# Row-half transposes into two banks, and a loop written out, in a fused attention and expert kernel

### What is the reference?

```python
# q, k, v: (4, 8, 576, 64); w_phi: (64, 128); all float32
def phi(x):
    proj = np.einsum('bhsd,df->bhsf', x, w_phi)
    proj = proj - np.max(np.abs(proj), axis=-1, keepdims=True)
    return np.concatenate([np.exp(proj), np.exp(-proj)], axis=-1)
q_p, k_p = phi(q), phi(k)
kv = np.einsum('bhsf,bhsd->bhfd', k_p, v)
z = np.sum(k_p, axis=2)
x = einsum('bhsf,bhfd->bhsd', q_p, kv) / (einsum('bhsf,bhf->bhs', q_p, z)[..., None] + 1e-06)
# x becomes (4, 576, 512); then a causal convolution of 5 taps along s, per channel,
gate = sigmoid(conv(x, conv_w))
x = (gate * (x @ w_val)) @ w_out
# then one of 8 experts for each token: the argmax of the logits, or the expert of the
# token before where the local gate says so
h = np.maximum(x[b, s] @ w1[e], 0.0)
out[b, s] = p[e] * (h @ w2[e])
```

### What does the change do?

Each transpose of 128 rows by 128 columns, which had the whole slab as its stationary and a 128 by 128 identity as its moving operand, becomes two. Half h takes rows 64h to 64h + 63 of the slab, with a 64 by 64 piece of the identity as its moving operand, and writes 64 columns of bank h. All eight q slabs now fill both banks at once, and so do the five x slabs and the mixed q slab; there are two groups and two signals in a step where there were four. ScalarE reads the same elements: q's exponentials by bank, x and the mixed slab from both banks with one instruction each (two for the mixed x). The hardware loop over pairs 1 to 8 is replaced by eight written-out steps on every engine.

```diff
@@ -59,9 +59,10 @@
     SLABS = G + 1
     KVW = D + 1
     VW = MIX * KVW + 2 * KVW
-    TURNS = 4
+    TURNS = 2
     PROJ = 3
     HALO = TAPS - 1
+    QMIX = (FULL + 1) * HALF
     LG = 3
     LGW = 32
     SEG = S + HALO
@@ -214,7 +215,8 @@
 
     ctx = ExitStack()
     with ctx:
-        turn_ps = [ctx.enter_context(nc.psum_tensor(f"turn{i}", [P, 512], F32)) for i in range(2)]
+        turn2 = ctx.enter_context(nc.psum_tensor("turn2", [P, 2, 512], F32))
+        turn_ps = [turn2[:, i, :] for i in range(2)]
         pair_ps = ctx.enter_context(nc.psum_tensor("pair_ps", [P, 2, 512], F32))
         mix_ps = ctx.enter_context(nc.psum_tensor("mix_ps", [P, 512], F32))
         num_ps = ctx.enter_context(nc.psum_tensor("num_ps", [P, 2, 512], F32))
...
@@ -619,43 +620,36 @@
 
         @block.tensor
         def _(pe):
-            def number_of(n, j):
-
-                return n.times(TURNS, j - 1) if n.k or not isinstance(n.loop, int) else min(j, 2)
-
-            def bank_free(number):
-
-                if not (isinstance(number, int) and number < 2):
-                    pe.wait_ge(turn_read, number - 1)
-
-            def turn_q(n, j):
-
-                bank = turn_ps[j]
+            def banks_free(n, group):
+
+                if not (isinstance(n.loop, int) and n.k == 0 and group == 0):
+                    pe.wait_ge(turn_read, n.times(TURNS, group))
+
+            def turn_halves(src, at):
+
+                for h in range(2):
+                    rows = slice(h * HALF, (h + 1) * HALF)
+                    ins = nc.tensor.transpose(turn2[:, h, at:at + HALF], src[rows], ident[rows, rows])
+                return ins
+
+            def turn_q(n):
+
                 pe.wait_ge(shifted_ok, n.times(PROJ, 3))
-                bank_free(number_of(n, j))
-                for s in range(FULL):
-                    ins = nc.tensor.transpose(bank[:, s * P:(s + 1) * P], shifted[:, SLABS + 1 + j * FULL + s, :], ident[:])
+                banks_free(n, 0)
+                for s in range(MIX):
+                    ins = turn_halves(shifted[:, SLABS + 1 + s, :], s * HALF)
                 ins.then_inc(turned, 1)
 
-            def turn_x(n, number, bank):
+            def turn_x(n):
 
                 pe.wait_ge(normed, n.times(1, 1))
-                bank_free(number)
-                for s in range(FULL):
-                    ins = nc.tensor.transpose(bank[:, s * P:(s + 1) * P], xo[:, s * P:(s + 1) * P], ident[:])
-                ins.then_inc(turned, 1)
-
-            def turn_x_mixed(bank):
-                return nc.tensor.transpose(bank[:, P:2 * P], xo[:, FULL * P:(FULL + 1) * P], ident[:])
-
-            def turn_mixed(n, first):
-
-                bank = turn_ps[1]
-                pe.wait_ge(turn_read, 2) if first else bank_free(number_of(n, 3))
-                ins = nc.tensor.transpose(bank[:, 0:P], shifted[:, SLABS + mixed_at(n), :], ident[:])
-                if not first:
-                    ins = turn_x_mixed(bank)
-                ins.then_inc(turned, 1)
+                for s in range(FULL + 1):
+                    ins = turn_halves(xo[:, s * P:(s + 1) * P], s * HALF)
+                return ins
+
+            def turn_mixed(n):
+
+                return turn_halves(shifted[:, SLABS + mixed_at(n), :], QMIX)
 
             def product(dst, x, w, first, last):
 
...
@@ -735,17 +729,17 @@
                 first = isinstance(n.loop, int) and n.k == 0
                 if left >= 1:
                     project_k(n + 1)
-                for j in range(2):
-                    turn_q(n, j)
+                turn_q(n)
                 for f in range(2):
                     sum_kv(n, f)
                 if first:
                     make_wog()
                 if left >= 1:
                     project_q(n + 1)
+                banks_free(n, 1)
                 if not first:
-                    turn_x(n + (-1), number_of(n, 2), turn_ps[0])
-                turn_mixed(n, first)
+                    turn_x(n + (-1))
+                turn_mixed(n).then_inc(turned, 1)
                 if left >= 2:
                     project_mixed(n + 2)
                 if first:
@@ -782,9 +776,6 @@
             pe.wait_ge(consts_made, CONSTS)
 
             step(Step(0, 0), PAIRS)
-            with pe.Fori(0, LOOPS) as g:
-                for j in range(4):
-                    step(Step(g, 1 + j), PAIRS)
             for n in last_pairs():
                 step(n, PAIRS - 1 - n.k)
 
@@ -807,9 +798,8 @@
                 for i in range(2 * CT):
                     val(b, i)
                     if b == 0 and i == 1:
-                        turn_x(Step(0, PAIRS - 1), ALL_TURNS - 2, turn_ps[0])
-                        bank_free(ALL_TURNS - 1)
-                        turn_x_mixed(turn_ps[1]).then_inc(turned, 1)
+                        banks_free(Step(0, PAIRS), 0)
+                        turn_x(Step(0, PAIRS - 1)).then_inc(turned, 1)
             pe.wait_ge(gated_ok, B * 2 * CT)
 
 
@@ -1003,14 +993,17 @@
 
         @block.scalar
         def _(act):
-            def number_of(n, j):
-                return n.times(TURNS, j - 1) if n.k or not isinstance(n.loop, int) else min(j, 2)
-
-            def exp_q(n, j):
-                at, w = (j * FULL, FULL) if j < 2 else (MIX, 1)
+            def exp_q(n):
+                for h in range(2):
+                    for f, sign in ((0, 1.0), (1, -1.0)):
+                        ins = nc.scalar.activation(q_phi[:, f, 0:MIX, h * HALF:(h + 1) * HALF],
+                                                   turn2[:, h, :].rearrange("p (s x) -> p s x", x=HALF), ACT.Exp, scale=sign)
+                return ins
+
+            def exp_q_mixed(n):
                 for f, sign in ((0, 1.0), (1, -1.0)):
-                    ins = nc.scalar.activation(q_phi[:, f, at:at + w, :].rearrange("p s x -> p (s x)"),
-                                               turn_ps[min(j, 1)][:, 0:w * P], ACT.Exp, scale=sign)
+                    ins = nc.scalar.activation(q_phi[:, f, MIX, :].rearrange("p (h x) -> p h x", h=2),
+                                               turn2[:, :, QMIX:QMIX + HALF], ACT.Exp, scale=sign)
                 return ins
 
             def read_kv(n):
@@ -1024,12 +1017,13 @@
                 return x_t[rows, c, bass.ds(b, 1), HALO + at:HALO + at + w].rearrange("p b s -> p (b s)")
 
             def read_x(n):
-                return nc.scalar.copy(x_into(n, slice(0, P), 0, FULL * P), turn_ps[0][:, 0:FULL * P])
+                return nc.scalar.copy(x_into(n, slice(0, P), 0, FULL * P).rearrange("p (s h x) -> p h s x", h=2, x=HALF),
+                                      turn2[:, :, 0:FULL * HALF].rearrange("p h (s x) -> p h s x", x=HALF))
 
             def read_x_mixed(n):
                 for h in range(2):
                     rows = slice(h * HALF, (h + 1) * HALF)
-                    ins = nc.scalar.copy(x_into(n, rows, FULL * P, HALF), turn_ps[1][rows, P + h * HALF:P + (h + 1) * HALF])
+                    ins = nc.scalar.copy(x_into(n, rows, FULL * P, HALF), turn2[rows, h, FULL * HALF:(FULL + 1) * HALF])
                 return ins
 
             def exp_k(n):
@@ -1041,21 +1035,17 @@
 
             def step(n, last=False):
                 first = isinstance(n.loop, int) and n.k == 0
-                for j in range(2):
-                    act.wait_ge(turned, number_of(n, j) + 1)
-                    exp_q(n, j).then_inc(turn_read, 1)
+                act.wait_ge(turned, n.times(TURNS, 1))
+                exp_q(n).then_inc(turn_read, 1)
                 read_kv(n)
                 if first:
                     act.wait_ge(wog_made, 1)
                     nc.scalar.copy(wogt[:], num_ps[:, 0, 0:P]).then_inc(wog_ok, 1)
+                act.wait_ge(turned, n.times(TURNS, 2))
                 if not first:
-                    act.wait_ge(turned, number_of(n, 2) + 1)
-                    read_x(n + (-1)).then_inc(turn_read, 1)
-                act.wait_ge(turned, number_of(n, 3) + 1)
-                ins = exp_q(n, 2)
-                if not first:
-                    ins = read_x_mixed(n + (-1))
-                ins.then_inc(turn_read, 1)
+                    read_x(n + (-1))
+                    read_x_mixed(n + (-1))
+                exp_q_mixed(n).then_inc(turn_read, 1)
                 if first:
                     act.wait_ge(wog_made, 2)
                     nc.scalar.copy(wog[:].rearrange("p c e -> p (c e)"), num_ps[:, 1, 0:P]).then_inc(wog_ok, 1)
...
@@ -1212,11 +1198,11 @@
                 dve.wait_ge(maxed, number)
                 if j == 0 and not start:
                     dve.wait_ge(k_phi_ok, n.times(2, -2))
-                    dve.wait_ge(turned, n.times(TURNS, 3 - 2 * TURNS))
+                    dve.wait_ge(turned, n.times(TURNS, 2 - 2 * TURNS))
                 if j == 1 and not (start and n.k == 0):
                     dve.wait_ge(k_phi_ok, n.times(2))
                 if j == 2 and not (start and n.k == 0):
```

(20 more changed lines are left out.)

### What did one profiled run look like?

How to read it: one execution, slowest core, us unless ns; L and a number is a source line. 1 busy time by engine, 2 the same in 40 slices (tenths; PEclk the granted TensorE clock), 3 DMA queues, 4 the chain that set the end, 5 groups by cost and what they waited for, 6 DMA issues and landing times. The chain is left out here.

```text
span 528.5 us, 13344 instructions
## 1 busy us (share of the span) xinstructions
PE 509.0 (96%) x5386; PEld 431.4 (82%) x5386; DVE 304.2 (58%) x492; ACT 262.1 (50%) x450; POOL 220.2 (42%) x224
## 2 busy tenths in 40 slices
PE   6998999999999999999998999999999999999993
PEld 5897999999999998678886777888887777888872
DVE  5686878889887654386515657522375568522231
ACT  3565676676785331553625556322555557422330
POOL 3079999999999950437610011001101102100001
PEclk9999999999999999999999999999999999999998
DMA  8465474655500000007579398211382876111101
GB/s 290 143 226 189 138 233 149 211 182 151 190 32 1 1 1 0 1 1 241 219 249 340 107 338 317 89 40 40 101 296 53 346 287 257 41 40 41 54 24 44
DMA packets 31351, 75.34 MB, mean 143 GB/s; under 512 B 4159, under 2 KB 4415, under 8 KB 31296
## 3 DMA queue, kind: packets, MB, share of 16 engines
q1 hardware_dynamic: 25600, 60.37, 33.9%
q0 software_dynamic: 3104, 9.46, 4.6%
q10 hardware_dynamic: 2592, 4.74, 3.1%
HBM read 57.46 MB, written 17.55 MB: 142 GB/s over the span
## 5 line engine op out<-in xcount | busy, mean ns | idle before, releaser
L568 POOL TENSOR_TENSOR gate<-gate,tap 128x576 f32<-128x576 f32 x64 | 93.2, 1456 | 5.3
L612 POOL DMA_INDIRECT out_rows<-o_sb,meta_cur x18 | 18.6, 1034 | 151.9 <-DVE o_sb L1450 151.9
L1437 DVE TENSOR_TENSOR h_t<-pair_ps,h_t 128x512 fp32r<-128x512 f32 x36 | 24.9, 690 | 88.4 <-ACT h_t L1177 88.4
L662 PE MATMUL turn<-wts,h_t 128*128 128x512 f32 x144 | 60.0, 417 | 0.7 <-issue 0.7
L662 PE MATMUL num_ps<-wts,y_t 128*128 128x512 f32 x144 | 59.5, 413 | 1.1 <-PEq L999 1.1
L663 PE MATMUL turn<-wts,h_t 128*128 128x512 f32 x144 | 57.0, 396 | 0.0
L663 PE MATMUL num_ps<-wts,y_t 128*128 128x512 f32 x144 | 56.9, 395 | 0.0
L664 PE MATMUL turn<-wts,h_t 128*128 128x512 f32 x144 | 56.8, 395 | 0.0
L664 PE MATMUL num_ps<-wts,y_t 128*128 128x512 f32 x144 | 56.8, 395 | 0.0
L1211 DVE TENSOR_REDUCE absmax<-pair_ps 128x8 f32<-128x1024 f32 x31 | 38.0, 1225 | 28.9 <-PE pair_ps L671 28.8
L1169 ACT ACTIVATE h_sb<-num_ps 128x512 f32<-128x512 f32 x36 | 21.6, 599 | 65.7 <-PE num_ps L664 65.7
(11 more groups left out here) (212 smaller groups left out, 1119.6 us busy)
## 6 DMA issues: line engine op xcount, KB each, us to landing
ring<-in_w SPq DMA_DIRECT2D x36, 512.0 KB, 7.1
stage<-in_w SPq DMA_DIRECT2D x28, 512.0 KB
kq_t<-in_kq SPq DMA_DIRECT2D x15, 576.0 KB, 6.2
sorted_rows<-padrow SPq DMA_DIRECT2D x9, 771.0 KB, 5.7
v_sb<-in_v_aug SPq DMA_DIRECT2D x16, 325.0 KB, 3.3
ysl<-sorted_rows ACTq DMA_DIRECT2D x18, 257.0 KB
wout_t<-in_w_out_t SPq DMA_DIRECT2D x1, 1024.0 KB, 8.7
wval_sb<-in_w_val SPq DMA_DIRECT2D x1, 1024.0 KB, 10.1
```

Source lines behind the costliest of these rows:

```text
L568: nc.gpsimd.tensor_tensor(g, g, tap[:, t % 2, :], ALU.add).then_inc(conv_step, 1)
L662: nc.tensor.matmul(dst, x[0], w[0], start=first, stop=False)
L1437: V.tensor_tensor(parts[1], proj_ps[half][:], parts[0].bitcast(F32), ALU.subtract).then_inc(ht_ok, 1)
```

### What were the times without the change?

| | |
|---|---|
| median of 3 runs | 529.83 us (529.63 to 530.59) |
| span of the profiled execution | 528.5 us |
| TensorE (PE) busy | 509.0 us, 96% |
| VectorE (DVE) busy | 304.2 us, 58% |
| ScalarE (ACT) busy | 262.1 us, 50% |
| GpSimd (POOL) busy | 220.2 us, 42% |
| the transposes of q, in groups of eight | 272 to 332 ns from start to end of each, overlapping |

### What happened to the run time?

Change in run time: +0.84%.

The changed kernel took 534.03 us (median of 11 runs, 531.86 to 538.45) against 530.23 us for the kernel before on the same chip (11 runs, 529.43 to 531.70): ratio 1.0084, 95% interval 1.0059 to 1.0109.

What follows compares the result with a forecast made beforehand. The prediction took TensorE, running through each step without a gap, to bound the kernel around the change, with the last sigmoid limiting the gain. Sum: 529.8 less 3.6, 526.2 us; range 524.6 to 530.6.

Steps and rivals of the forecast that it cites:

- 5 to 9 us in the pairs: Sixteen pair steps on TensorE: total gain from cheaper half transposes, from 0.3 to 0.6 us a step; little more than half reaches the end.
- changes little: Loop over pairs on TensorE: writing it out removes one jump back, with little effect since the pairs behind are written out.
- a pair of halves costs 75 to 105 ns: TensorE transposes: estimate if halves overlap as the projection's do and moving columns set the pace, against about 129 ns full.
- The rival that weight loads set the pace: TensorE transposes: a pair costs 136 ns or more, 14 slabs lose 0.1 to 0.4 us a step, 533 us; slower: 0.20.
- 0.3 to 0.6 us a step: Each TensorE step of near 9.15 us: gain from 14 slabs transposed in halves, 5 to 9 us in the pairs.
- x's transposes would begin to wait for VectorE: x's transposes in each step: the gain's first half may meet VectorE, which normalises x only 0.31 us before its transpose.
- the late convolution would hold back the gain: Last batch's gate: GpSimd's convolution gets no faster, so TensorE can gain 4.1 us plus some tenths before the sigmoid binds.
- fixed at 192.3 us: End of GpSimd's convolution: taken as 192.29 and no faster, with the last batch's sigmoid at 194.46 and first gated product at 198.57.
- the loop could be written out because the pairs behind it are: Loop over pairs: writing it out removes one jump back and changes little, as the later pairs are written out already.

### Why was the prediction wrong?

It forecast 526.2 us, from 524.6 to 530.6, and the time was 534.03 us, against 530.23 us for the kernel before (ratio 1.0084, interval 1.0059 to 1.0109).

The main cause of the slower time is that TensorE waits for its own instructions. In the trace of the changed kernel it stood still ten times, 12.6 us in all, with every semaphore and operand ready; the kernel before did so once, for 1.7 us. All ten waits lie at multiples of 256 instructions from one another, and each ended 2.2 to 2.5 us after a transfer of 16,384 bytes of code had begun. The 10.9 us more of them took back nearly all of the 11.7 us that the shorter transposes gave.

The step that failed is the one that took "5 to 9 us in the pairs" from the price of the transposes alone, beside the sentence that writing out the loop "changes little". The sum had no term for the supply of code. Neither the writing out nor the halves need cost anything: the loop written out with full transposes took 531.33 us (ratio 1.0012, interval 0.9997 to 1.0028), with code waits of 1.2 us; half transposes in a loop of two steps, whose code stays where it is, took 529.51 us (ratio 0.9970, interval 0.9957 to 0.9983). Together they ask for new code at 424 passes and weight loads in 8.76 us, 48 a microsecond, where the written-out kernel with full transposes asks for 396 in 9.16, 43 a microsecond.

That it is the pace and not the number of instructions is the reading that fits best, and is in part argued. With fewer instructions than before, 384 a step, but 45 a microsecond, the waits rose from 1.2 to 4.5 us, in a single execution. With 14 small transposes added to the full ones, so as many instructions a step as in the change, no code wait was left; but these were so slow that a step took 13.2 us, so this shows a far slower pace alone.

The second part of the cause is the clock. In the profiled execution the records show the granted clock at half, 1.2 GHz in place of 2.4, for two stretches of 3.4 us. One stands behind the longest wait for code, of 1.76 us. The other stands behind a wait of 2.74 us for a late transfer of k and q, which is no wait for code. Late transfers and what followed from them are some 4 us of this execution, an estimate: 2.7 us of waiting more, 1.2 us for 72 passes that took 3.54 us in place of 2.32, and 0.3 us for the group behind them. The execution is 4.4 us above the median. The spread, 531.86 to 538.45 us, goes with the clock: the runs with a mean granted clock of 0.996 took 531.86, 532.89 and 533.01 us, those with 0.986 and 0.987 took 537.75 and 538.45. But even the best lie above the longest run of before, 531.70 us, so the code waits are enough without it.

Point by point:

- That a pair of halves costs 75 to 105 ns: 74 ns, just below the range, against 129 ns for a full transpose by the same measure. The rival that weight loads set the pace, 136 ns or more, was wrong; the mechanism of row halves worked. The forecast of 0.3 to 0.6 us a step was too small for its own price, since 14 slabs at 54 ns less each are 0.76 us; measured were 0.77 us a step, 11.7 us in all. So the gain in the transposes was undersized and the loss to code left out. The Trainium skill, page "TensorE: Matmul & The Clock Gate", section "The mechanism", says of tile positions that a weight load overlaps running matmuls "only when row_grp differs". The trace does not settle whether this is why halves are fast: for full transposes too it has loads beside a running pass (a load from 97.64 us, the pass before it from 97.58 to a modelled end at 97.91). What it shows is that the two halves of a slab start 6 ns apart and slabs 62 ns apart, where full transposes start 109 ns apart.
- That x's transposes would begin to wait for VectorE: right, 0.3 us in five steps, 1.5 us in all. New and not foreseen was one wait of 1.2 us for ScalarE in the last step.
- That the late convolution would hold back the gain: it had nothing to hold back in the changed kernel, where the last sigmoid ended 7 us before its use. It holds once the code waits are gone: with the loop of two steps the products with `w_val` began 2.85 us earlier and ended 1.75 us earlier, with 2.9 us of waiting for the last sigmoid. With two of the five taps left out on both sides they began 4.0 and ended 3.9 us earlier. The convolution itself was not fixed at 192.3 us as supposed: it ended at 195.4 us in that kernel.
- That the loop could be written out because the pairs behind it are: the profile before did show one wait of 1.7 us without a releaser in the middle of a uniform group, in the first round of the loop. It was the one sign of the cost, and the prediction passed over it.

Keeping the old loop would not have helped. With halves and the loop of four steps the kernel took 548.13 us: the body had 1,696 passes and weight loads in place of 1,584 and no longer stayed between rounds. Code was transferred all through the second round, and the jump back cost a wait of 6.1 us. Seven small matmuls added to each step of the kernel before, with its full transposes and its loop, brought a wait of 4.6 us at the same jump. So it is the size of the body and not the form of the transposes. Where between the two sizes the limit lies was not measured.

Open: what decides when a transfer of code is begun, and so which of the boundaries cost and which don't (eleven of the 21 between the first and the last of these waits had none); and how much more than 0.3% the loop of two steps could give. Full transposes in that loop took 530.01 us, so at the median the halves are worth 0.5 us there, with intervals that overlap (0.9957 to 0.9983 and 0.9968 to 1.0017). With it and the last sigmoid in four parts the median was 529.61 us (ratio 0.9954, interval 0.9926 to 0.9982), but its four runs with the highest granted clock took 526.2 to 528.2 us, and what is left in the way is the code at the loop's beginning: in its profile 3.1 us of waiting at the first jump back, and 6.8 us at half clock behind it.

### What carries over to other kernels?

Where TensorE runs through short instructions without a gap, code is an operand too: count passes and weight loads per microsecond (written out, 43 a microsecond came with 1.2 us of such waits here, 48 with 12.6 us), look for waits of half a microsecond to two without a releaser inside uniform groups, and compare their places with multiples of 256 instructions, the waits for semaphores counted too. A small loop that stays (here 848 passes and weight loads) frees an engine of that; one that is slightly too large was worse than none (548.13 us against 534.03), so before adding instructions to a loop's body see in the trace whether code is still transferred in its second round. Before a gain in one phase is added to the total, look for the engine that will end it next; here the last sigmoid, which in the loop of two steps took 1.1 of the 2.85 us.

### What was not expected of the hardware?

- A small transpose (64 rows, 64 columns) ahead of a full one in the same bank and columns cost 0.46 us for the pair (66.08 to 66.54 us), while 16 halves in a row take 37 ns each (0.59 us) and eight full ones 129 ns each (1.03 us). Mixing the two forms was far dearer than either.
- A matmul pass with one moving column took 118 ns (14 in 1.65 us), more than a pass of the sums over k with 65 columns (34 ns). Its weights fill all 128 columns, theirs 64.
- Behind a pause of 1.8 us the clock was at half for 3.4 us; after the 3.1 us at the loop's first jump back, for 6.8 us. A pause isn't needed: in the kernel with the slow mixed pairs the clock fell to half for 3.4 us three times between 80 and 170 us, with no wait, each time while TensorE ran those pairs.
